# Both first MLP matmuls of an attention and two-MLP kernel by 2x2x2 blocks with seven products, one MLP after the other

### Which function is being tuned?

```python
# q, k, v: 1 x 6016 x 256; weights 256 x 2048 (in) and 2048 x 256 (out), all float32
qn = q / (np.linalg.norm(q, axis=1, keepdims=True) + 1e-06)
kn = k / (np.linalg.norm(k, axis=1, keepdims=True) + 1e-06)
s = kn.transpose(0, 2, 1) @ qn / tau          # 256 x 256
a = np.exp(s - s.max(-1, keepdims=True))
a /= a.sum(-1, keepdims=True) + 1e-09
x = (v @ a).reshape(6016, 256)

h = x @ w_in                                   # first MLP
g = h * np.clip(h + 3.0, 0.0, 6.0) / 6.0
x = g @ w_out

h = x @ w2_in                                  # second MLP
g = np.maximum(h, 0.0) ** 2
return g @ w2_out
```

### What was edited?

Two token blocks and two hidden tiles (ht and ht + 8) with the two input halves make a 2x2x2 block product. It is computed by Winograd's variant of Strassen's scheme: seven products of 128 x 128 weights with 502 columns, in place of eight. The weight blocks are A11, A12, A22 and four sums S1 to S4, the inputs B11, B21, B22 and four sums T1 to T4. A bank can take two products by accumulation; the other sums are made by ScalarE (a copy, e1) and VectorE (u2, h12, u3, h22, h21). The second matmul ("use") stays as it is, four hidden tiles of output banks at a time. GpSimd forms the input sums and the sums of w2_in. One pass over all 12 blocks (six pairs of blocks by eight pairs of tiles, 48 units of seven products) makes the first MLP and writes its result to DRAM; another reads it back and makes the second. The second MLP's weights take the place of the first's during the last pair of blocks of the first pass. The loops become unrolled instructions. In the diff the removed lines are left out, as they stand above.

```diff
+A11, A12, A22, S1, S2, S3, S4 = range(7)
+B11, B21, B22, T1, T3, T2, T4 = range(7)
+NC = 7
...
+    PAIRS = HT // 2
+    UPP = NBLK // 2
+    UNITS = 2 * UPP
+    NS = UNITS * PAIRS
+    HALF = UPP * PAIRS
+    FH = F // 2
...
+        y1_dram = nc.dram_tensor("y1_dram", (NBLK, P, CT, TB), F32, kind="Internal").ap()
...
+        def x_source(c):
+            return {B11: x_raw[:, 0, 0, :], B21: x_raw[:, 0, 1, :], B22: x_raw[:, 1, 1, :], T1: t_sb[:, 0, 0:TB],
+                    T3: t_sb[:, 1, 0:TB], T2: x_raw[:, 1, 0, :], T4: x_raw[:, 0, 1, :]}[c]
...
+            def load_x(uu):
+                if uu >= 1:
+                    sp.wait_ge(x_split, NC * uu)
+                if uu < UPP:
+                    src, b = v, 2 * uu
+                else:
+                    src, b = y1_dram, 2 * (uu - UPP)
+                    sp.wait_ge(y_out[0], 16 * (uu - UPP + 1))
+                    sp.wait_ge(y_out[1], 16 * (uu - UPP + 1))
+                sp.dma_start(x_raw[:, 0, :, :], src[b]).then_inc(x_in, 16)
+                sp.dma_start(x_raw[:, 1, :, :], src[b + 1]).then_inc(x_in, 16)
...
+            def load_w2(p):
+                sp.wait_ge(aw_split, 2 * NC)
+                if p >= 1:
+                    sp.wait_ge(w2_split, p)
+                for kt in range(CT):
+                    src = w2_in[kt * P:(kt + 1) * P, :].rearrange("p (h t c) -> t p h c", h=2, c=P)[p]
+                    dst = w2_raw[:, 0:8:7, :] if kt == 0 else w2_raw[:, 1:3, :]
+                    sp.dma_start(dst, src).then_inc(w2_in_ready, 16)
+            def store_y(uu, n):
+                sp.wait_ge(y_copied[n], uu + 1)
+                dst, b = (y1_dram, 2 * uu) if uu < UPP else (out, 2 * (uu - UPP))
+                sp.dma_start(dst[b + n], y_sb[:, n, :, :]).then_inc(y_out[n], 16)
...
+            def block_sums(uu):
+                b11, b21, b12, b22 = x_raw[:, 0, 0, :], x_raw[:, 0, 1, :], x_raw[:, 1, 0, :], x_raw[:, 1, 1, :]
+                pool.wait_ge(x_in, 32 * (uu + 1))
+                nc.gpsimd.tensor_tensor(t_sb[:, 0, 0:TB], b12, b11, ALU.subtract).then_inc(t_ready, 1)
+                nc.gpsimd.tensor_tensor(t_sb[:, 1, 0:TB], b12, b22, ALU.subtract).then_inc(t_ready, 1)
+                pool.wait_ge(t_ready, 4 * uu + 2)
+                nc.gpsimd.tensor_tensor(b12, b11, t_sb[:, 1, 0:TB], ALU.subtract).then_inc(t_ready, 1)
+            def last_block_sum(uu):
+                b21, b12 = x_raw[:, 0, 1, :], x_raw[:, 1, 0, :]
+                pool.wait_ge(t_ready, 4 * uu + 3)
+                pool.wait_ge(x_split, NC * uu + B21 + 1)
+                nc.gpsimd.tensor_tensor(b21, b12, b21, ALU.subtract).then_inc(t_ready, 1)
...
+            def product(s, bank, a, b, first):
+                uu, p = divmod(s, PAIRS)
+                return three_passes(ps[:, bank, 0:TB], w7_hi[:, p, a, :], w7_lo[:, p, a, :],
+                                    x_hi[uu % 2][:, b, 0:TB], x_lo[uu % 2][:, b, 0:TB], first, True)
+            def products_1(s):
+                uu, p = divmod(s, PAIRS)
+                if p == 0:
+                    pe.wait_ge(x_split, NC * (uu + 1))
+                if uu == 0 and p % 4 == 0:
+                    pe.wait_ge(aw_split, NC * (p // 4 + 1))
+                if uu == UPP:
+                    pe.wait_ge(w2_split, p + 1)
+                if s >= 1:
+                    pe.wait_ge(g_ready[G11], s)
+                product(s, BA, A11, B11, True).then_inc(p1_done, 1)
+                if s >= 1:
+                    pe.wait_ge(u3_ready, s)
+                product(s, BB, S2, T2, True).then_inc(p6_done, 1)
+                if s >= 1:
+                    pe.wait_ge(h21_ready, s)
+                product(s, BD, A22, T4, True).then_inc(p4_done, 1)
+                if s >= 1:
+                    pe.wait_ge(h12_ready, s)
+                product(s, BC, S1, T1, True).then_inc(p5_done, 1)
+            def products_2(s):
+                pe.wait_ge(e1_ready, s + 1)
+                product(s, BA, A12, B21, False).then_inc(p2_done, 1)
+                pe.wait_ge(u2_ready, s + 1)
+                product(s, BB, S3, T3, False).then_inc(p7_done, 1)
+            def products_3(s):
+                pe.wait_ge(h22_ready, s + 1)
+                product(s, BC, S4, B22, False).then_inc(p3_done, 1)
+            def use(s, i):
+                uu, p = divmod(s, PAIRS)
+                f, n = {G11: (0, 0), G22: (1, 1), G21: (1, 0), G12: (0, 1)}[i]
+                pe.wait_ge(g_split[i], s + 1)
+                if i == G11 and (uu == 0 or uu == UPP):
+                    pe.wait_ge(wo_split, (uu // UPP) * PAIRS + p + 1)
+                opens = i in (G11, G22) and p == 0
+                if opens and uu >= 1:
+                    pe.wait_ge(y_copied[n], uu)
                 for m in range(CT):
                     cols = slice(m * P, (m + 1) * P)
...
+                    last = three_passes(ps[:, Y + 2 * n + m, 0:TB], wo_hi[:, p, f, cols], wo_lo[:, p, f, cols],
+                                        g_hi[:, i, 0:TB], g_lo[:, i, 0:TB], opens,
+                                        i in (G21, G12) and p == PAIRS - 1)
+                last.then_inc(g_used[i], 1)
+            for s in range(NS + 1):
+                if s < NS:
+                    products_1(s)
+                if s >= 1:
+                    use(s - 1, G11)
+                    use(s - 1, G22)
+                if s < NS:
+                    products_2(s)
+                if s >= 1:
+                    use(s - 1, G21)
+                    use(s - 1, G12)
+                if s < NS:
+                    products_3(s)
...
+            def high_aw(g, a, src, scale):
+                nc.scalar.activation(w7_hi[:, 4 * g:4 * g + 4, a, :], src.rearrange("p (t c) -> p t c", c=P), ACT.Copy,
+                                     scale=scale).then_inc(aw_hi_ready, 1)
+            for g in range(2):
+                if g == 1:
+                    act.wait_ge(aw_split, NC)
+                act.wait_ge(aw_done, 4 * g + 2)
+                nc.scalar.activation(a22_f32[:, :], ps[:, 4 * g + 1, :], ACT.Copy, scale=row[:, 1:2]).then_inc(a22_copied, 1)
+                high_aw(g, A22, ps[:, 4 * g + 1, :], row[:, 1:2])
+                act.wait_ge(aw_done, 4 * g + 3)
+                nc.scalar.activation(a11_f32[:, :], ps[:, 4 * g + 2, :], ACT.Copy, scale=row[:, 0:1]).then_inc(a11_copied, 1)
+                high_aw(g, A11, ps[:, 4 * g + 2, :], row[:, 0:1])
+                act.wait_ge(aw_done, 4 * g + 4)
+                high_aw(g, A12, ps[:, 4 * g + 3, :], row[:, 1:2])
+                for n, a in enumerate((S1, S3, S2, S4)):
+                    act.wait_ge(s_ready, 4 * g + n + 1)
+                    high_aw(g, a, s_f32[:, a - S1, :], 1.0)
...
+            for s in range(NS + 1):
+                uu, p = divmod(s, PAIRS)
+                if s < NS:
+                    act.wait_ge(p1_done, s + 1)
+                    nc.scalar.activation(e1[:, :], ps[:, BA, 0:TB], ACT.Copy).then_inc(e1_ready, 1)
+                if s >= 1:
+                    if first_mlp(s - 1):
+                        act.wait_ge(h12_ready, s)
+                        relu(s - 1, G12, h12[:, :])
+                    high(s - 1, G21)
+                    high(s - 1, G12)
+                if s < NS:
+                    if x_block(s):
+                        high_x(*x_block(s))
+                    if w2_pair(s) is not None:
+                        high_w2(w2_pair(s))
+                    if wo_pair(s) is not None:
+                        high_wo(wo_pair(s))
+                    act.wait_ge(p2_done, s + 1)
+                    relu(s, G11, ps[:, BA, 0:TB])
+                    high(s, G11)
+                if p == 0 and uu >= 1:
+                    copy_y(uu - 1, 0)
+                if s < NS:
+                    if first_mlp(s):
+                        act.wait_ge(h22_ready, s + 1)
+                        relu(s, G22, h22[:, :])
+                        act.wait_ge(h21_ready, s + 1)
+                        relu(s, G21, h21[:, :])
+                    high(s, G22)
+                if p == 0 and uu >= 1:
+                    copy_y(uu - 1, 1)
...
+            for c in range(NC):
+                low_x(0, c)
             dve.wait_ge(row_ready, 1)
...
+            def low_aw_psum(g, a, i, m):
+                nc.vector.scalar_tensor_tensor(
+                    out=w7_lo[:, 4 * g:4 * g + 4, a, :], in0=ps[:, 4 * g + i, :].rearrange("p (t c) -> p t c", c=P),
+                    scalar=row[:, m:m + 1], in1=w7_hi[:, 4 * g:4 * g + 4, a, :].bitcast(F32),
+                    op0=ALU.mult, op1=ALU.subtract).then_inc(aw_split, 1)
+            def low_aw_sum(g, a):
+                low(w7_lo[:, 4 * g:4 * g + 4, a, :], s_f32[:, a - S1, :].rearrange("p (t c) -> p t c", c=P),
+                    w7_hi[:, 4 * g:4 * g + 4, a, :]).then_inc(aw_split, 1)
+            for g in range(2):
+                dve.wait_ge(aw_done, 4 * g + 1)
+                dve.wait_ge(a22_copied, g + 1)
```

(234 more changed lines are left out.)

372 lines of the change are left out of this document (112 added, 260 removed).

### What did one profiled run look like?

One profiled execution on the slowest core, in us unless ns is written; L12 is line 12 of the kernel. 1 busy time (PEld: TensorE's weight loads), 2 busy tenths in 40 slices (PEclk: granted clock), 3 DMA queues, 4 the chain that ended last, 5 costly groups with the idle time before them and its releaser, 6 DMA issues.

```text
span 1124.0 us, 13582 instructions
## 1 busy us (share of the span) xinstructions
PE 1114.9 (99%) x4882; PEld 921.3 (82%) x4882; DVE 578.0 (51%) x846; ACT 505.7 (45%) x865; POOL 0.8 (0%) x7
## 2 busy tenths in 40 slices
PE   8999999999999999999999999999999999999998
PEld 7888788888888888888888888888888888888887
DVE  6886445454454444544545445544445445454443
ACT  6675444444443444434444444444444444443443
POOL 0000000000000000000000000000000000000000
PEclk9999999999999999999999999999999999999999
DMA  9641000100100100100000010010010010000000
GB/s 359 249 150 38 1 1 1 37 0 0 37 0 0 37 0 0 37 0 0 13 23 0 0 37 0 0 37 0 0 37 0 0 37 0 0 18 1 0 19 19
DMA packets 13393, 33.28 MB, mean 30 GB/s; under 512 B 1216, under 2 KB 5568, under 8 KB 13376
## 3 DMA queue, kind: packets, MB, share of 16 engines
q1 hardware_dynamic: 13376, 33.05, 8.3%
HBM read 26.88 MB, written 6.17 MB: 29 GB/s over the span
## 4 chain that ended last, share of the span: by engine, by line
PE 98%; DVE 1%; DMA 1%; ACT 0%; SPq 0%; issue 0%
PE ps L368 32%; PE ps L366 32%; PE ps L367 32%; PE ps L348 3%; DMA k_sb<-in_k 1%; DVE norms L579 0%; DVE y_lo L610 0%; ACT y_hi L481 0%; DVE s_sb L584 0%; DVE top L587 0%; SPq L257 0%; DVE v_raw L659 0%; ACT s_sb L467 0%; DVE aT_lo L549 0%; PE ps L342 0%
## 5 line engine op out<-in xcount | busy, mean ns | idle before, releaser
L508 ACT ACTIVATE u<-ps 128x502 f32<-128x502 f32 x384 | 226.6, 590 | 589.1 <-PE ps L368 589.1
L634 DVE SCALAR_TENSOR_TENSOR u<-ps,u 128x502 f32<-128x502 f32 x192 | 130.7, 681 | 267.5 <-ACT u L508 267.4
L549 DVE TENSOR_TENSOR g_lo<-u,g_hi 128x502 fp32r<-128x502 f32 x384 | 258.8, 674 | 8.2 <-ACT g_hi L518 8.2
L631 DVE SCALAR_TENSOR_TENSOR u<-u,ps 128x502 f32<-128x502 f32 x192 | 130.1, 678 | 240.8 <-ACT u L508 240.0
L518 ACT ACTIVATE g_hi<-u 128x502 fp32r<-128x502 f32 x384 | 236.7, 616 | 0.3 <-PE ps L368 0.3
L368 PE MATMUL ps<-g_hi,w2o_lo 128*128 128x502 f32 x384 | 152.0, 396 | 0.0
L368 PE MATMUL ps<-g_hi,wo_lo 128*128 128x502 f32 x384 | 151.5, 394 | 0.0
L366 PE MATMUL ps<-g_hi,wo_hi 128*128 128x502 f32 x384 | 149.7, 390 | 1.0 <-DVE y_lo L610 1.0
L366 PE MATMUL ps<-v_hi,aw_hi 128*128 128x502 f32 x384 | 150.7, 392 | 0.0
L368 PE MATMUL ps<-v_hi,aw_lo 128*128 128x502 f32 x384 | 150.5, 392 | 0.0
L367 PE MATMUL ps<-g_lo,w2o_hi 128*128 128x502 f32 x384 | 150.4, 392 | 0.0
(11 more groups left out here) (79 smaller groups left out, 845.4 us busy)
## 6 DMA issues: line engine op xcount, KB each, us to landing
v_raw<-in_v SPq DMA_DIRECT2D x12, 502.0 KB, 3.7
out_y<-y_sb SPq DMA_DIRECT2D x11, 502.0 KB, 3.3
q_sb<-in_q SPq DMA_DIRECT2D x10, 512.0 KB, 11.4
k_sb<-in_k SPq DMA_DIRECT2D x10, 512.0 KB, 12.5
w_raw<-in_w_out SPq DMA_DIRECT2D x8, 512.0 KB, 6.4
wi_raw<-in_w_in SPq DMA_DIRECT2D x4, 512.0 KB, 13.3
w_raw<-in_w_in SPq DMA_DIRECT2D x4, 512.0 KB, 4.3
q_sb<-in_q SPq DMA_DIRECT2D x2, 256.0 KB, 8.8
```

Of the source, the lines that this page charges most:

```text
L508: nc.scalar.activation(u[:, f % UB, :], ps[:, H0 + f % HB, 0:TB], ACT.Relu, bias=3.0 if kind == "A" else 0.0).then_inc(u_ready, 1)
L549: return nc.vector.tensor_tensor(out_, in_, hi.bitcast(F32), ALU.subtract)
L631: ins = nc.vector.scalar_tensor_tensor(out=u[:, f % UB, :], in0=u[:, f % UB, :], scalar=6.0, in1=h, op0=ALU.min, op1=ALU.mult)
L634: ins = nc.vector.scalar_tensor_tensor(out=u[:, f % UB, :], in0=h, scalar=0.0, in1=u[:, f % UB, :], op0=ALU.max, op1=ALU.mult)
```

### How long did it take before?

| | |
|---|---|
| three runs, median (lowest to highest) | 1126.02 us (1125.37 to 1126.46) |
| profiled execution, its span | 1124.0 us |
| TensorE matmul busy | 1114.9 us, 99% |
| VectorE busy | 578.0 us, 51% |
| ScalarE busy | 505.7 us, 45% |
| GpSimd busy | 0.8 us |
| chain of work that ended last | 98% TensorE |
| granted TensorE clock, mean | 1.000 |

### Did it help?

The kernel now needs 3.2% less time.

The changed kernel takes 1090.84 us, the median of four runs (1090.46 to 1091.10), against 1126.24 us before: a ratio of 0.9682, interval 0.9670 to 0.9694, so it is 35 us faster. The profiled execution has a span of 1089.3 us.

What follows compares the result with a forecast made beforehand. The prediction took TensorE to bound the kernel: 1126.0 us less 65.9 for removed matmuls, plus 9 for the start, 4 for the second weights and 4 for first units and tail, gives 1077 us, range 1065 to 1098.

Steps and rivals of the forecast that it cites:

- The saving: In both first layers, 21 matmuls per unit stand for 24; 96 units lose 288 at 0.2287 us, 65.9 us.
- VectorE, with 14 operations of 0.60 us: Per unit, VectorE's 14 operations take 8.4 us, under TensorE's 45 matmuls, 10.3 us; few waits expected in steady state.
- The middle: Loading the second weights costs VectorE and ScalarE about 1.7 us more in each of eight units, estimated 4 us net.
- The start: Before the first unit's corrections, input splits and fused-weight work queue on VectorE: about 9 us of TensorE waits.
- the layers' first units and the tail: First unit of either layer and longer copies and splits behind the last product: 4 us given back.
- The strongest other side: Correction loop does not fit; 96 units each wait 0.7 us, 67 us, giving 1144 us; chance of slower 0.05.

### Why was the prediction right, and where its sizes were off?

The main cause is the removed matmuls. TensorE was busy without a gap before, and it is again in the changed kernel's ordinary units (those outside the start and the last pair of blocks of the first MLP), so a unit costs its number of matmuls. With one product of each unit done twice the kernel took 1150.4 us, 59.5 us more than with seven, slower even than the kernel before. The time of 1090.8 us is 14 us above the forecast of 1077 us, and that is mainly one term, the loading and splitting of the second MLP's weights.

- **The saving, forecast as 288 matmuls at 0.2287 us, 65.9 us.** Right, and a little low: from the stores of results 70 us, 66 by the number (288 at 0.2291) and the rest by closer matmuls (0.2282 against 0.2291 us). Why they start closer is not shown.
- **The forecast that VectorE, with 14 operations of 0.60 us, stays under TensorE's 10.3 us.** Right for ordinary units, where TensorE has no gap. But the count missed 1.2 us in which VectorE stands idle in each unit that splits an input block, seven of eight. It waits for ScalarE's high part of an input block, which stands in ScalarE's queue behind a tile that VectorE has only just gated. VectorE's round is then 9.6 us, not 8.4, and its slack under TensorE 0.7 us, not 1.9. Taking the wait away did not pay: with ScalarE's high part moved ahead, the crowded units fell from 11.77 to 11.11 us, but an ordinary pair of blocks grew from 82.15 to 82.8 us and the kernel took 1091.6 us; by the trace, GpSimd's input sums then came sooner and stretched VectorE operations ahead of an addition that TensorE waits for.
- **The middle, the last pair of blocks of the first MLP, in which the second MLP's weights are loaded and split: forecast as 4 us.** This is the term that failed: with 1 us in the pair after it, it measured 18 us. The forecast took 1.7 us more of work in each of eight units, 13.6 us, and put 4 us net, with no row for what would hide the rest. VectorE's round had no room for it: with 1.6 us of VectorE's starts added to a round of 9.6 us, and with two of its splits slowed, a unit took 11.77 us in place of 10.27. TensorE waited 1.0 to 2.0 us in each of seven units, and 5.6 us in the eighth, where the last weight sums came late from GpSimd. Without the second weights the kernel took 1073.2 us, 17.6 us less, and the middle was as short as any other stretch. With only the split of the second w_out moved to later units, a unit of the middle fell to 11.05 us and the middle by 4.8 us; the next pair grew by 2.3 us. That kernel took 1086.7 us, but 2.7 us of the 4.1 less stood in its trace before the fused weight, where nothing was changed. With GpSimd's last weight sums ahead of the input sums that wait for a load, the middle fell by about 3 us in the trace, while the time of 1088.9 us is not clear of the interval.
- **The start, forecast as 9 us of waits, with 4 us more for the layers' first units and the tail.** The trace shows 13.6 us lost between the fused weight and the second unit: 8.1 us in four waits, near the forecast, and 5.5 us mostly in matmuls at the lower clock, which the forecast did not have. Which work sets the whole of it stays open: with three input splits ahead of the softmax the first wait ended 2.5 us earlier, the next grew by 2.3, and the kernel took 1091.3 us. Another 2.6 us were lost earlier, in the scores (the product of k and q), where matmuls start 0.43 us apart from 9.4 to 13.4 us. Five of the seven profiled executions of the changed kernel and its variants lost 2 to 3 us there, and two lost none, so the change does not force it; whether it makes it likelier is not shown. The tail gave about 1.5 us.
- **The strongest other side, that each unit waits 0.7 us for the corrections.** It did not happen in ordinary units. In seven units of the middle it did, with 1.0 to 2.0 us each, 9.7 us together, because VectorE's round was too long there; the wait of 5.6 us in the eighth has another cause, GpSimd's late sums.

The sum from the trace is 70 us saved, 18 given back in the middle and 18 at start and end: 34 us, against 34.7 us between the profiled executions. That the forecast missed by just the 14 us of the middle is in part luck: the 4 us more that were saved and the 5 us more that start and end cost nearly cancel.

### What carries over to other kernels?

Fewer products pay per matmul where the matrix engine is the one without gaps, as long as the additions fit under it. Count the in-order engine's round with its idle time, not its operations alone: an engine at 84% of its time with 1.2 us of waiting in each round has far less room than the share says. And look for the few units that carry a second duty (a load of the next weights), because there such a round is over its limit and each extra operation is paid. A change of one engine's order can also move another engine's work: here splits done sooner brought GpSimd's sums sooner, beside operations that TensorE waits for.

### What did the runs show of the hardware?

GpSimd's sums lengthened VectorE's subtractions of two SBUF operands: 0.94 and 0.89 us beside its sums at 545 to 547 us, 0.67 us otherwise. Beside its 128x502 input sums a subtraction and a gate of the same size took 1.53 and 1.55 us, at 831 to 834 us of the kernel with ScalarE's input split moved ahead. At 41.4 us a 128x512 addition took 1.62 us beside GpSimd's input sums, and 0.69 us in the kernel before, where GpSimd did nothing then. GpSimd's own 128x128 sums went from 0.46 to 0.94 us at the same time. An addition with one operand in PSUM, at 546.66 us, kept its 0.67 us. The Trainium skill's page "SBUF — State Buffer", section "Who interferes with whom", says that a VectorE instruction with two SBUF inputs contends with a GpSimd instruction that reads SBUF, and one with at most one SBUF input, outside the 2-port performance modes, does not: the trace agrees on both.

After a wait of 3.9 us at 66 to 70 us TensorE's granted clock was 0.50 from 70 to 74 us, and matmuls started 0.42 us apart in place of 0.23. With the waits of 1.0 to 2.0 us in each unit of the middle, it stayed at 1.00 from 500 to 590 us. After the wait of 5.6 us that ended at 594.41 us it was 0.50 from 595 to 597 us.
